# Gated attention before two expert layers: running sums of decays that restart once per two tiles

## What was changed

Within a unit the running sum no longer restarts at the second tile, except in the first unit, whose two tiles are still summed apart. After its last use there, the column of `resets` at which the second tile begins is set to one on the used partitions, by one small copy. A tile that is the first of a later unit then adds to the state without the multiplication by `ends`; if it is the first of a batch, it copies the state instead. The second tile of a unit multiplies by `ends` of its own, which is now the decay over the unit. LIMIT goes from 40 to 60.

```diff
-LIMIT = 40.0
+LIMIT = 60.0
...
+def fades(i):
+
+    return i < UT or i % UT == UT - 1
+
+
+def fades_before(i):
+
+    return sum(keyed(n) and fades(n) and n % CHUNKS > 0 for n in range(i + 1))
...
                 dve.wait_ge(kv_ps, n + 1)
-                if i % CHUNKS == 0:
+                if i % CHUNKS == 0 and fades(i):
                     vec.tensor_tensor(kept[:, :, :], kv, faded, ALU.mult).then_inc(state_ready, 1)
+                elif i % CHUNKS == 0:
+                    vec.tensor_copy(kept[:, :, :], kv).then_inc(state_ready, 1)
+                elif not fades(i):
+                    vec.tensor_tensor(kept[:, :, :], kept[:, :, :], kv, ALU.add).then_inc(state_ready, 1)
                 else:
                     vec.tensor_tensor(kept[:, :, :], kept[:, :, :], kv, ALU.add).then_inc(state_added, 1)
-                    dve.wait_ge(state_added, n - i // CHUNKS)
+                    dve.wait_ge(state_added, fades_before(i))
                     vec.tensor_tensor(kept[:, :, :], kept[:, :, :], faded, ALU.mult).then_inc(state_ready, 1)
...
             tile_sum_up(0, tile_log, tile_summed)
             tile_sum_up(1, f_log, f_summed)
+            dve.wait_ge(f_summed, 1)
+            vec.tensor_copy(resets[:, :].rearrange("p (a t c) -> p a t c", a=PAIRS, t=UT)[:, :, 1, 0],
+                            cst[:, C_RESET + 1:C_RESET + 2].to_broadcast([P, PAIRS])).then_inc(resets_ready, 1)
             tile_scale(0, tile_grow, tile_k, tile_q)
             cap(1)
             tile_scale(1, grow_ready, k_scaled, q_scaled)
+            dve.wait_ge(resets_ready, 2)
             sum_up(1)
```

## What the kernel has to compute

```python
B, H, S, D = 4, 8, 768, 48
f = 1.0 / (1.0 + np.exp(-f_logit))
for t in range(S):
    state = f[:, :, t, :, None] * state + np.einsum('bhd,bhe->bhde', k[:, :, t], v[:, :, t])
    y[:, :, t] = np.einsum('bhd,bhde->bhe', q[:, :, t], state)
# x = y as (3072, 384)
# then a top-2 mixture of 8 experts (384 -> 1024 -> 384, relu),
# then h = x @ w_in; out = (h - tanh(h)) @ w_out   (384 -> 2048 -> 384)
```

## The kernel as it stood

| | |
|---|---|
| Median of 3 runs | 1051.28 us (1049.86 to 1058.26) |
| The profiled execution's own time | 1051.08 us |
| Its span in the profile | 1049.2 us |
| TensorE matmul (PE) | 1005.4 us busy, 96% |
| VectorE (DVE) | 447.9 us busy, 43% |
| ScalarE (ACT) | 334.4 us busy, 32% |
| GpSimd (POOL) | 273.7 us busy, 26% |
| Chain that ended last | PE 88%, DVE 4%, issue 2%, ACT 1% |

### Its profile

One profiled execution on the slowest core, in us unless ns is written; L12 is line 12 of the kernel. 1 busy time (PEld: TensorE's weight loads), 2 busy tenths in 40 slices (PEclk: granted clock), 3 DMA queues, 4 the chain that ended last, 5 costly groups with the idle time before them and its releaser, 6 DMA issues.

```text
span 1049.2 us, 15276 instructions
## 1 busy us (share of the span) xinstructions
PE 1005.4 (96%) x6390; PEld 894.0 (85%) x6390; DVE 447.9 (43%) x916; ACT 334.4 (32%) x605; POOL 273.7 (26%) x162
## 2 busy tenths in 40 slices
PE   5998877999999999999999999999999999999998
PEld 4877666889999999999999998888888888888887
DVE  7999866232322222222223225634434344344332
ACT  6765442122222222122222214433333333233332
POOL 1004534636143250707061444201102002010000
PEclk9999888999999999999999999999999999999999
DMA  9998525343314131413233033201102011010000
GB/s 360 407 400 305 176 77 216 118 170 109 110 54 162 39 134 49 169 50 112 107 110 110 29 143 100 57 16 46 45 4 72 16 46 46 1 61 0 31 1 31
DMA packets 33482, 112.47 MB, mean 107 GB/s; under 512 B 4353, under 2 KB 17793, under 8 KB 28673
## 3 DMA queue, kind: packets, MB, share of 16 engines
q0 software_dynamic: 10032, 60.56, 16.3%
q1 hardware_dynamic: 23376, 50.88, 13.7%
HBM read 76.82 MB, written 34.60 MB: 106 GB/s over the span
## 4 chain that ended last, share of the span: by engine, by line
PE 88%; DVE 4%; issue 2%; ACT 1%; DMA 1%; another core or an unknown queue 1%; POOL 1%; SPq 0%; DVEq 0%; ACTq 0%
PE bank L1016 21%; PE bank L1041 19%; PE bank L1066 19%; PE bank L1078 19%; PE bank L998 2%; PE bank L956 1%; PE bank L902 1%; PE bank L911 1%; PE bank L1037 1%; PE bank L1036 1%; DVE am L1259 1%; POOL expert_rows L495 1%; PE bank L940 1%; PE bank L1053 1%
## 5 line engine op out<-in xcount | busy, mean ns | idle before, releaser
L1445 DVE SCALAR_TENSOR_TENSOR g_lo<-bank,g_hi 128x384 fp32r<-128x384 f32 x128 | 71.4, 558 | 326.1 <-ACT g_hi L690 317.7
L1041 PE MATMUL bank<-slots,g_hi 128*128 128x384 f32 x768 | 196.3, 336 | 0.0
L1078 PE MATMUL bank<-g_hi,slots 128*128 128x512 f32 x576 | 192.7, 389 | 0.0
L690 ACT ACTIVATE g_hi<-bank 128x384 fp32r<-128x384 f32 (+1 forms) x128 | 66.5, 519 | 361.9 <-PE bank L1037 189.8
L1016 PE MATMUL bank<-dx_hi,slots 128*128 128x448 f32 (+1 forms) x768 | 173.2, 361 | 5.0 <-issue 3.9
L1066 PE MATMUL bank<-dx_hi,slots 128*128 128x512 f32 x576 | 148.6, 393 | 0.6 <-DVE dx_lo L1635 0.6
L1016 PEld LDWEIGHTS bank<-dx_hi,slots 128*128 128x128 f32 x768 | 137.6, 190 | 11.7 <-issue 4.0
L1041 PEld LDWEIGHTS bank<-slots,g_hi 128*128 128x128 f32 x768 | 139.5, 188 | 2.6 <-DVE d_out L1618 0.2
L1041 PE MATMUL bank<-slots,g_lo 128*128 128x384 f32 x384 | 128.9, 336 | 0.0
L1078 PEld LDWEIGHTS bank<-g_hi,slots 128*128 128x128 f32 x576 | 108.1, 188 | 22.4
L1066 PEld LDWEIGHTS bank<-dx_hi,slots 128*128 128x128 f32 x576 | 106.6, 188 | 22.1 <-issue 0.9
(11 more groups left out here) (138 smaller groups left out, 1117.5 us busy)
## 6 DMA issues: line engine op xcount, KB each, us to landing
raw_w<-w_all POOLq DMA_DIRECT2D x20, 1536.0 KB, 6.8
qk<-qk_t SPq DMA_DIRECT2D x11, 1024.0 KB, 8.9
expert_rows<-raw_w POOLq DMA_DIRECT2D x6, 1536.0 KB, 10.5
xg<-expert_rows SPq DMA_DIRECT2D x16, 576.0 KB, 4.2
expert_outs<-d_out SPq DMA_DIRECT2D x48, 192.0 KB, 2.0
vt<-v_pad SPq DMA_DIRECT2D x12, 512.0 KB, 9.3
ft<-f_t SPq DMA_DIRECT2D x11, 512.0 KB, 6.5
out<-d_out SPq DMA_DIRECT2D x18, 256.0 KB, 2.1
```

Of the source, the lines that this page charges most:

```text
L690: nc.scalar.activation(g_hi[:, s % 2, 0:n], pDH[s % 2][:, 0:n], ACT.Relu).then_inc(m_hhi, 1)
L1041: done = mm(pD[j][:, 0:D], g_part[:, s % 2, first:first + P], w_part, start=c == 0 and q == 0, stop=c == FK - 1 and q == 2)
L1078: done = mm(pD[j][:, :], slots[:, at:at + P], g_part[:, s % 2, :], start=c == 0 and n == 0, stop=c == FC - 1 and n == 2)
L1445: done = vec.scalar_tensor_tensor(g_lo[:, s % 2, 0:whole], pDH[s % 2][:, 0:whole], 0.0, g_hi[:, s % 2, 0:whole].bitcast(F32), ALU.max, ALU ...
```

## Timing with the edit

Slower: a run takes 0.51% more time than it did.

The changed kernel took 1058.66 us (median of 35 runs, 1053.68 to 1066.66) and the kernel before, in as many runs, 1052.14 us (1047.33 to 1060.56). The medians are 6.5 us apart and the means 5.3 us. The ratio is 1.0051, with a 95% interval of 1.0035 to 1.0066: slower by about 5 us. The profiled execution of the changed kernel took 1057.47 us, its span is 1055.6 us.

The account below looks back on a forecast made before the run. TensorE was taken to bound the attention stage at 20 to 40 us, VectorE from about 51 to 84, then several engines in turn; 0.9 + 0.9 - 0.2 = 1.6 us off 1051.3 gave 1049.7 us, range 1046.0 to 1053.0.

Parts of the forecast that it names:

- Within 1%: Outcome class for the whole kernel's time, under 1% faster or slower than before; chance 0.96, against 0.02 for each side beyond.
- What binds up to 84 us, and two multiplications there on the path: Attention stage: TensorE bounds at 20 to 40 us, VectorE from about 51 to 84; dropping tiles 8 and 10's multiplications saves 0.9 us.
- The setup copy: During setup: one strided copy of four columns, at most 169 ns, plus a wait for the scan; charged 0.2 us.
- The copies from PSUM that replace multiplications: Attention stage, VectorE: three 402 ns multiplications become copies out of PSUM, saving nothing or 0.1 us each; counted as nothing.
- Half of the later four multiplications: Attention stage, after tile 10, where GpSimd's scatters, ScalarE and TensorE alternate on the chain: half the dropped multiplications count, saving 0.9 us.
- The way to a slower kernel: Between 85 and 165 us: shifted loads and scatters delay the first expert tile 2 to 3 us, giving 1053.5 us.

## Review

### Why the prediction was wrong

The prediction was 1049.7 us, 1.6 us faster, in a range of 1046.0 to 1053.0 us. Measured were 1058.66 us, and 0.51% (0.35 to 0.66%) more than the kernel before. "Within 1%" had the largest chance and came true, but the direction was wrong and the range missed.

**The main cause.** Dropping one multiplication, the one after tile 14, costs the time, and it does so only because GpSimd scatters rows there. It stood just where GpSimd issues its first twelve row scatters (indirect DMAs, which carry finished rows to their experts). In the changed kernel's trace VectorE's instructions lie otherwise against the scatters, fewer scatters take longer than 0.97 us, and more of them are issued back to back; meanwhile signals between the other engines arrive up to 5.5 us late, in the next group of scatters up to 7.8 us. With only that one multiplication put back, as one by ones, the changed kernel is as fast as before (ratio 0.9998, 0.9960 to 1.0035); with only that one dropped and all others there, it has the loss (1.0078, 1.0044 to 1.0112). With plain copies of the same bytes in place of the scatters the changed kernel is 1.5 us faster than the kernel before treated likewise (1039.81 against 1040.66 us by medians). With pauses put between the scatters of the first group the changed kernel is back at a ratio of 1.0006 (0.9981 to 1.0030). That the loss needs both the dropped multiplication and the scatters is shown by these times; that it runs through the late signals is read from single traces, of which one, with tile 14's multiplication put back, has waits for late signals of up to 4.7 us, its first expert tile at 168.06 us, and no loss.

Step by step:

- **What binds up to 84 us, and two multiplications there on the path, 0.9 us: right.** From tile 0 to tile 12 the kernel before takes 64.94 us and the changed one 64.04 us, and with plain copies for the scatters 64.92 and 63.99 us.
- **The setup copy, 0.2 us: right in size.** It takes 171 ns; the kernel before with the copy alone has a ratio of 1.0008 (0.9976 to 1.0039). The changed kernel's trace reaches tile 0 1.5 us later; ScalarE waited there 1.2 us longer for the second tile's load (it starts on it at 6.48 us, not 5.24), which the copy, at 10.12 us, cannot cause.
- **The copies from PSUM that replace multiplications save nothing: right,** 400 ns against 402 ns.
- **Half of the later four multiplications counted as gain, 0.9 us: this step failed.** It took VectorE's time behind 84 us as time on a path that changes engines, where less work can gain or do nothing. The trace of the kernel before already showed the other thing: waits with no releaser in the profile (2.65 us for ScalarE at 106.22 us, 2.93 us for VectorE at 108.48 us), all of them while GpSimd scatters. Less work of VectorE there changes when the scatters go out: with the late multiplications alone dropped the ratio is 1.0067 (1.0043 to 1.0092) in seven executions, by the means over all rounds 1.0039: a loss of 4 to 7 us where 0.9 us of gain was counted.
- **The way to a slower kernel was named but sized too small.** The prediction gave 1053.5 us to a shift of loads and scatters against each other that holds back the first expert tile by 2 to 3 us. The shift was real; what it did was not a scatter that landed late, but matmuls, copies and masks that waited for signals, and it cost about 7 us: the 1.5 us of gain that shows with the scatters taken out, and 5.3 us lost. The first expert tile is held back by 4.0 us in the traces (its matmuls start at 170.00 us, not 166.04), where the prediction had 2 to 3.
- **The range was too narrow for the kernel.** Three runs before the change lay between 1049.86 and 1058.26 us; thirty-five lay between 1047.33 and 1060.56 us.

The slower clock is read here as a part of the bill, and not as a cause of its own. TensorE's granted clock from 106 to 110 us is 0.50 of full speed in the changed kernel (1.2 GHz, the lower of its two levels) and 0.66 in the kernel before, and it fell when TensorE had been busy for only 2.42 of the 4 us from 102 to 106 us. No run takes the slower clock and the late signals apart:

```profile
106.00:110.00 4.00, 2.59 (x16) 2.03 (x15) 0.17 (x1) 0.00 (x0) 3.09 (x4) 0.50 0.41 154
```

In these 4 us VectorE is busy for 0.17 us, ScalarE not at all, and GpSimd for 3.09 us.

That VectorE's instructions hold up a scatter is read from durations alone (0.97 us at the shortest, 2.74 us under the scan and the addition and multiplication behind it, ending within 0.01 us of the multiplication's end). The Trainium skill, page "SBUF — State Buffer", section "Who interferes with whom", says that VectorE and GpSimd share one pair of ports, which an instruction locks for its whole length, and that a GpSimd DMA which looks stalled by VectorE was short of port time for writing its descriptors. The trace agrees that the scatter waits, and not on what for: the page names copies, casts and `tensor_scalar` among those that can take the pair, and infers that `tensor_tensor` does not stall the descriptors, while here the 2.74 us lie under the scan and two `tensor_tensor` instructions, and the `tensor_scalar` starts at 98.39 us, when the scatter ends. The measurement decides. The same section says that TensorE and ScalarE never wait on anyone, in a passage on these ports; they do wait here, for signals, and no run here shows by which way GpSimd's close issue of scatters delays those.

What stays open: how the late signals come about, and whether by the scatters' close issue or by their number under way; why dropping only the early multiplications costs something too (1.0033, 1.0001 to 1.0065), which a shift of VectorE's instructions against the scatters would explain but no run isolated; whether tile 14's multiplication is special among the late ones, since no other was put back alone; and the 2.3 us that the changed kernel's trace has more behind tile 23 (881.05 us), where the single traces of the other kernels lie between 876.36 and 881.65 us.

### What to carry to other kernels

When GpSimd issues indirect DMAs back to back, look in the waits for releasers that the profile cannot name, on several engines at once; in such a stage the signals between engines can be what binds, and making another engine faster there can lose more than it saves. Consider spacing such DMAs out on purpose, by waits or by work of GpSimd's own, rather than leave the spacing to what VectorE happens to do, since then a saving elsewhere can move it. Here the spacing of one group won the loss back and no more (1.0006, 0.9981 to 1.0030), because the next group followed at once. A sum of durations is good for a stage with one binding engine (0.9 us forecast and found here); for a stage with shared resources give it a range wide enough for a loss of several times the saving.

### What the runs showed of the hardware

An indirect DMA of 128 rows of 1,536 bytes keeps GpSimd 0.97 us with 0.30 us between two, and up to 3.07 us while VectorE runs a scan and what follows it; twelve plain DMAs of the same bytes take 6.38 us, 0.53 us each. With unbroken rows of scatters a signal from TensorE came 5.5 us after its last matmul in one group and 7.8 us after it in the next; with plain copies no such wait was left, and the kernel before was 0.6% faster with them than with its scatters (0.9939, 0.9916 to 0.9961). Pauses of 0.75 us plus the wait for them, before each of eight scatters, made the stretch from tile 12 to tile 16 8.6 us shorter while GpSimd did more work.
